# Dense filler products in the attention units, weights requested later, x loaded by 128 tokens, another order on VectorE

### Which function is being tuned?

```python
# r, k, v: (4 batches, 8 heads, 768 tokens, 48)
for t in range(S):
    kt, vt, rt = (k[:, :, t], v[:, :, t], r[:, :, t])
    cur = np.einsum('bhd,bhe->bhde', u[None] * kt, vt)
    y[:, :, t] = np.einsum('bhd,bhde->bhe', rt, state + cur)
    state = w[None, :, :, None] * state + np.einsum('bhd,bhe->bhde', kt, vt)
# x: y as (batch, token, 384)
h = np.maximum(x @ w_in, 0.0)                # 384 -> 1024
u, v = (h[..., :d_ff // 2], h[..., d_ff // 2:])
v_n = (v - mu) / np.sqrt(var + 1e-06)        # over 512
v_s = np.einsum('ts,bsd->btd', w_spatial, v_n) + b_spatial[None, :, None]
x = (u * v_s) @ w_out                        # 512 -> 384
# second network: relu(x @ w_in2), a convolution of 3 taps, h * sigmoid(conv), @ w_out2
```

### What does the change do?

TensorE gets products whose results nobody reads: ten before the first unit, six in each of the six lone units after its update, and two ahead of the next unit's coarse levels (all 128x128). The six loads of w1 begin with the second unit's turn of the queue instead of the start, and their split begins two units later; the last two pieces are split in the first woven batch. x is loaded in six pieces of 128 tokens per batch. SyncE waits in the woven batches until a unit's load has landed before it issues another, and spreads the stores of x2. VectorE carries the state of a unit on before it prepares the next levels, and places the first gate ahead of `prepare(b, 1)`. In the last batch of the first network one `u_tile` goes ahead of the first `out_tile`.

```diff
--- before.py
+++ after.py
@@ -30,6 +30,7 @@
 SLOTS = 2
 EPS = 1e-6
 WARM_UP = 10
+WARM_UNIT = (6, 2)
 PASSES = ((0, 0), (0, 1), (1, 0))
 
 
@@ -44,9 +45,9 @@
 PIECE2 = OFF2[-1] // PIECES2
 
 
-def keep_warm(pe, out, left, right):
-
-    for _ in range(WARM_UP):
+def keep_warm(pe, out, left, right, times=WARM_UP):
+
+    for _ in range(times):
         pe.matmul(out, left, right, start=True, stop=True)
 
 
@@ -237,28 +238,30 @@
                 sp.dma_start(y_pairs[par][:, :, bass.ds(n * C, C)],
                              y[ROW[par]:ROW[par] + D, k, :, :]).then_inc(y_stored[k], 16)
 
-        def load_x(b, h):
-
-            for k in range(2):
-                units = b * (NC // 2) + ((2, 1)[k] if h == 0 else NC // 2)
-                sp.wait_ge(y_stored[k], START + 32 * units)
-                sp.sem_inc(sp_held, 1)
+        def load_x(m):
+
+            b, i = divmod(m, NC)
+            h = i // (NC // 2)
+            sp.wait_ge(y_stored[m % 2], START + 32 * (m // 2 + 1))
             if b:
-                sp.wait_ge(xT_low, 2 * KX * b + (KX if h else -KX))
+                sp.wait_ge(xT_low, 2 * KX * (b - 1) + KX * (h + 1))
             else:
                 sp.wait_ge(wtok_ready, 1)
             sp.sem_inc(sp_held, 1)
-            sp.dma_start(x_in[:, :, h * HS:(h + 1) * HS], y_d.rearrange("(k p) t -> p k t", p=128)[
-                :, :, bass.ds(b * S + h * HS, HS)]).then_inc(x_loaded[h], 16)
-
-        def store_x2(b, h):
-
-            for j in range(KX):
-                sp.wait_ge(x2_low, KX + 2 * KX * b + KX * h + j + 1)
-                sp.sem_inc(sp_held, 1)
-                sp.dma_start(x2_d[bass.ds(b, 1), :, :, j, h * HS:(h + 1) * HS].rearrange(
-                    "o p a t -> p (o a) t").bitcast(fp32),
-                             x2s[:, j, :, :].bitcast(fp32)).then_inc(x2_stored[j], 16)
+            sp.dma_start(x_in[:, :, i * C:(i + 1) * C], y_d.rearrange("(k p) t -> p k t", p=128)[
+                :, :, bass.ds(m * C, C)]).then_inc(x_loaded[h], 16)
+
+        def x_landed(m):
+            b, i = divmod(m, NC)
+            sp.wait_ge(x_loaded[i // (NC // 2)], 16 * (NC // 2 * b + i % (NC // 2) + 1))
+
+        def store_x2(b, h, j):
+
+            sp.wait_ge(x2_low, KX + 2 * KX * b + KX * h + j + 1)
+            sp.sem_inc(sp_held, 1)
+            sp.dma_start(x2_d[bass.ds(b, 1), :, :, j, h * HS:(h + 1) * HS].rearrange(
+                "o p a t -> p (o a) t").bitcast(fp32),
+                         x2s[:, j, :, :].bitcast(fp32)).then_inc(x2_stored[j], 16)
 
         for k in range(2):
             sp.sem_inc(y_stored[k], START)
@@ -271,57 +274,71 @@
         sp.dma_start(mask[:, :], mask_d).then_inc(mask_in, 16)
         load_kr(1, 1)
         load_kv(1, 1)
-        load_w1(0)
-        sp.dma_start(bsp[:, :], bsp_d.to_broadcast([128, S])).then_inc(bias_in, 16)
-        sp.dma_start(convw[:, :, :], conv_d).then_inc(bias_in, 16)
         for n in range(NC):
             k = n % 2
-            if n + 1 < PIECES1:
-                load_w1(n + 1)
             sp.wait_ge(pair_done, START + n + 1)
             load_kr(n + 2, k)
             sp.wait_ge(y_done, START + n + 1)
             load_kv(n + 2, k)
+            if n:
+                load_x(n - 1)
             store_y(n, k)
-            if n == NC - 2:
-                load_x(0, 0)
-        load_x(0, 1)
+            if n:
+                load_w1(n - 1)
+        load_x(NC - 1)
+        load_w1(PIECES1 - 1)
+        sp.dma_start(bsp[:, :], bsp_d.to_broadcast([128, S])).then_inc(bias_in, 16)
+        sp.dma_start(convw[:, :, :], conv_d).then_inc(bias_in, 16)
 
         def batch(b):
-
             def first(i):
-                n, _, k = unit_of(b, i)
+                n, pair, k = unit_of(b, i)
                 if begun(b, i):
                     return
+                ahead = not final(b) and has_next(b, i)
+                if ahead and i:
+                    sp.wait_ge(y_done, START + n)
+                    load_kv(n + 1, 1 - k)
                 store_y(n - 1, 1 - k)
-                if i == 0:
-                    load_x(b, 1)
-                if not final(b) and has_next(b, i):
+                load_x(n - 1)
+                if ahead and i == 0:
                     load_kv(n + 1, 1 - k)
-                if i == 1 and b:
-                    store_x2(b - 1, 1)
 
             def third(i):
-                n, _, k = unit_of(b, i)
+                n, pair, k = unit_of(b, i)
                 if i + 2 < NC or has_next(b, NC - 1):
                     sp.wait_ge(pair_done, START + n + 1)
+                    sp.wait_ge(kv_in[1 - k], 16 * ((n + 1) // 2 + 1))
                     sp.sem_inc(sp_held, 1)
                     load_kr(n + 2, k)
 
+            def kr_landed(i):
+                n, pair, k = unit_of(b, i)
+                if i + 2 < NC or has_next(b, NC - 1):
+                    sp.wait_ge(kr_in[k], 16 * ((n + 2) // 2 + 1))
+
             first(0)
             if final(b):
-                store_x2(b - 1, 1)
+                x_landed(NC * B - 1)
+                store_x2(b - 1, 0, KX - 1)
+                for j in range(KX):
+                    store_x2(b - 1, 1, j)
                 return
             third(0)
+            if b:
+                kr_landed(0)
+                store_x2(b - 1, 0, KX - 1)
             for i in range(1, 4):
                 first(i)
                 third(i)
-            first(4)
-            load_x(b + 1, 0)
-            store_x2(b, 0)
-            third(4)
-            first(5)
-            third(5)
+                if b:
+                    kr_landed(i)
+                    store_x2(b - 1, 1, i - 1)
+            for i in range(4, NC):
+                first(i)
+                third(i)
+                kr_landed(i)
+                store_x2(b, 0, i - 4)
 
         for b in range(B):
             batch(b)
@@ -572,20 +589,22 @@
             place_pairs(b, 0)
             if not final(b):
                 inverse_root(b, 0)
+            carry_unit(b, 1)
             prepare(b, 0)
             statistics(b, 3)
-            carry_unit(b, 1)
             statistics(b, 4)
             statistics(b, 5)
             variance(b, 1)
             inverse_root(b, 1)
             place_coarse(b, 1)
             place_pairs(b, 1)
-            prepare(b, 1)
-            if b:
+            if final(b):
                 low_x2(b - 1, 1)
             gate(b, 0)
+            prepare(b, 1)
             carry_unit(b, 2)
+            if b and not final(b):
+                low_x2(b - 1, 1)
             gate(b, 1)
             place_coarse(b, 2)
             place_pairs(b, 2)
@@ -681,6 +700,9 @@
             ahead(b, 0)
             if b:
                 low_gated(b - 1, 7)
+            else:
+                for i in range(PIECES1 - 2, PIECES1):
+                    low_w1(i)
             for i in range(3):
                 low_vn(b, i)
             own(b, 1)
@@ -708,7 +730,8 @@
         for n in range(NC):
             apply_u(n, n % 2)
             scale_k(n + 1, (n + 1) // 2, (n + 1) % 2)
-            low_w1(n)
+            if n > 1:
+                low_w1(n - 2)
         for b in range(B - 1):
             batch(b)
         b = B - 1
@@ -774,17 +797,20 @@
             copy(y[:, k, :, :].rearrange("p h (x t) -> p x h t", x=2), src).then_inc(y_ready, 1)
 
         base(0, 0)
+        fade(0, 0, 0, start_ready, faded_early)
         for n in range(NC):
             k = n % 2
-            fade(n, k, 0, start_ready, faded_early)
-            high_w1(n)
             fade(n, k, 1, middle_ready, faded_late)
             base(n + 1, 1 - k)
+            if n + 1 < NC:
+                fade(n + 1, 1 - k, 0, start_ready, faded_early)
             evict_y(n, n // 2, k)
+            if n > 1:
+                high_w1(n - 2)
 
         def split_x(b, h):
 
-            act.wait_ge(x_loaded[h], 16 * (b + 1))
+            act.wait_ge(x_loaded[h], 16 * (NC // 2) * (b + 1))
             if b:
                 act.wait_ge(u_prod, NJ * b - (0 if h else QU))
             for j in range(KX):
@@ -854,6 +880,8 @@
         def batch(b):
             own(b, 0)
             relu_v(b, 0)
+            if b == 0:
+                high_w1(PIECES1 - 1)
             relu_v(b, 1)
             ahead(b, 0)
             relu_v(b, 2)
@@ -937,6 +965,7 @@
         split_x(0, 0)
         act.wait_ge(fn_loaded, START)
         act.activation(fn[:, 1:2], fn[:, 0:1], ACT.Sqrt)
+        high_w1(PIECES1 - 2)
         for b in range(B - 1):
             batch(b)
         last_one(B - 1)
@@ -968,10 +997,12 @@
                                 "p (n g) -> p n g", g=g), left, right, start=True, stop=True)
             return last
 
-        def coarse(n):
-
+        def coarse(n, warm_up=0):
+
+            pe.wait_ge(placed, len(PLACED) * n + 3)
+            pe.sem_inc(pe_held, 1)
+            keep_warm(pe, psum[:, LEVELS, 0:128], wtok[:, 0:128], wtok[:, 0:128], warm_up)
             pe.wait_ge(coarse_ready, n + 1)
-            pe.wait_ge(placed, len(PLACED) * n + 3)
```

(11 more changed lines are left out.)

### What does the profiler show before the change?

The page is one execution under the profiler, slowest core; times in us unless marked ns, Lnnn a source line. Parts: engine busy times, 40 slices in busy tenths (PEclk is TensorE's granted clock), DMA queues, the critical chain, the costliest instruction groups (busy, mean ns, idle before and its releaser), DMA issues. The chain is left out here.

```text
span 679.2 us, 21990 instructions
## 1 busy us (share of the span) xinstructions
PE 642.2 (95%) x9456; PEld 602.5 (89%) x9456; DVE 442.2 (65%) x782; ACT 284.3 (42%) x619; POOL 236.6 (35%) x198
## 2 busy tenths in 40 slices
PE   4889898999999899999899999998999999999998
PEld 4788777899987799987799989898999999999997
DVE  5756675666768656768756644323887777877874
ACT  3343434112235212224411315434755755665665
POOL 3546405221214323113422202465335434433433
PEclk9655597999999899999999999999999999999999
DMA  7455511224322423432133310600505105100101
GB/s 243 141 151 179 140 60 48 63 75 154 99 83 57 136 67 100 137 101 66 51 114 89 125 27 31 240 16 1 140 1 138 72 1 139 71 1 1 71 0 70
DMA packets 34999, 59.44 MB, mean 88 GB/s; under 512 B 2912, under 2 KB 27616, under 8 KB 34912
## 3 DMA queue, kind: packets, MB, share of 16 engines
q1 hardware_dynamic: 30208, 51.11, 24.0%
q0 software_dynamic: 4704, 7.08, 4.1%
HBM read 41.66 MB, written 16.52 MB: 86 GB/s over the span
## 5 line engine op out<-in xcount | busy, mean ns | idle before, releaser
L64 PE MATMUL psum<-w,vn 128*128 128x384 f32 x576 | 112.8, 346 | 5.9 <-DVE work L513 5.7
L1485 POOL TENSOR_TENSOR gated<-work,gated 128x383 fp32r<-128x383 f32 x64 | 77.1, 1224 | 117.9 <-ACT gated L1404 117.9
L64 PEld LDWEIGHTS psum<-w,vn 128*128 128x128 f32 x576 | 101.2, 192 | 8.6 <-DVE work L513 6.1
L412 DVE COPY_PREDICATED blocks<-mask,psum 128x256 f32<-128x256 int32 x96 | 49.1, 512 | 90.8 <-ACT blocks L727 47.8
L64 PE MATMUL acc<-w,gated 128*128 128x384 f32 x576 | 106.1, 338 | 0.4 <-POOL gated L1485 0.4
L64 PEld LDWEIGHTS acc<-w,gated 128*128 128x128 f32 x576 | 101.3, 188 | 0.8 <-POOL gated L1485 0.8
L966 PEld LDWEIGHTS psum<-lev 48*64 48x64 f32 x3840 | 75.4, 153 | 20.0 <-issue 18.9
L966 PE MATMUL psum<-lev 48*64 48x32 f32 x3840 | 82.4, 236 | 10.5 <-issue 5.1
L727 ACT ACTIVATE gated<-work 128x384 fp32r<-128x384 f32 x32 | 16.8, 524 | 134.0 <-DVE work L517 132.1
L1454 DVE SCALAR_TENSOR_TENSOR work<-hidden,convw,work 128x383 f32<-128x383 f32 x64 | 62.8, 982 | 3.2 <-ACT work L1387 3.0
L1461 DVE TENSOR_TENSOR work<-hidden,gate 128x383 f32<-128x383 f32 x64 | 35.7, 558 | 40.2 <-ACT gate L1396 39.8
(11 more groups left out here) (86 smaller groups left out, 996.9 us busy)
## 6 DMA issues: line engine op xcount, KB each, us to landing
kr<-in_kr SPq DMA_DIRECT2D x24, 448.0 KB, 4.0
kv<-in_kv SPq DMA_DIRECT2D x24, 416.0 KB, 3.8
w_raw<-in_w SPq DMA_DIRECT2D x10, 768.0 KB, 6.8
first_out<-x2s SPq DMA_DIRECT2D x18, 384.0 KB, 3.9
attention_out<-y SPq DMA_DIRECT2D x48, 96.0 KB, 2.2
x_in<-attention_out SPq DMA_DIRECT2D x8, 576.0 KB, 4.4
x_other<-first_out POOLq DMA_DIRECT2D x4, 1152.0 KB, 8.1
out_dram<-out SPq DMA_DIRECT2D x24, 192.0 KB, 2.0
```

Of the source, the lines that this page charges most:

```text
L64: last = pe.matmul(out, left(a, k), right(c, k), start=(first and k == ks[0] and n == 0), stop=(final and k == ks[-1] and n == 2))
L412: last = dve.copy_predicated(free(out, g, [(HP * W, 2), (2 * g, HP * W // (2 * g)), (1, g)]), free(mask[:, :], at, [(0, 2), (g, HP * W // ...
L1485: pool.tensor_tensor(gated[:, g % 2, 1, lo:hi], work[:, g % 2, lo:hi], gated[:, g % 2, 0, lo:hi].bitcast(fp32), ALU.subtract).then_inc(g_l ...
```

### How fast was the old version?

| what | value |
|---|---|
| median of 3 runs | 679.39 us (675.22 to 680.75) |
| the profiled execution's own time | 681.03 us |
| its span in the profile | 679.2 us |
| mean granted TensorE clock, share of full | 0.947 |
| TensorE busy | 642.2 us, 95% of the span |
| VectorE busy | 442.2 us, 65% |
| ScalarE busy | 284.3 us, 42% |
| GpSimd busy | 236.6 us, 35% |

### What was predicted before the run?

Up to about 90 us the prediction took TensorE at half clock as the limit. Gains summing to 15.5 us, less 1 us for weight splits moved into the first woven batch, led to 665 us, range 654 to 680 us.

### Faster or slower?

Run time went up by 3.2%.

The change made the kernel slower: 696.25 us median of 6 runs (695.09 to 697.2), against 678.87 us for the kernel before on the same chip. The ratio is 1.0315, with a 95% interval from 1.0269 to 1.0361.

The account below looks back on a forecast made before the run.

Parts of the forecast that it names:

- 1 us off: First woven batch: weight splits moved into it were to take 1 us off the summed gain.
- The strongest way to the other side: Six lone units: fillers leave the clock at half and lengthen each by 3 us, about 697 us; chance of slower 0.10.
- Full clock in the units: Lone units: fillers hold full clock, units take about 8 us; four give back 9 us, the first two perhaps 2 us.
- The weights requested later: Stall at 34 to 37 us: weights no longer crowd the first loads, giving some 2 us.
- The first dense products: Start of the first network's dense products: they begin at full clock, giving 2.5 us.
- The order on VectorE: Woven batches: the other order counts as nothing, because TensorE is nearly always busy there.

### Why was the prediction wrong?

**The main cause.** The change moved the high part of each weight piece on ScalarE from the middle of a lone unit to behind the eviction of its y. GpSimd works in program order, and its order has the low part of that piece ahead of scaling k and r by u for the next unit. So the scaling could not start before the old unit's end plus 1.5 us on ScalarE and 3.4 us on GpSimd, and TensorE's pair products waited for it: units so held took 16.2 to 16.4 us instead of 10.3 us. With the scaling put ahead of the split, and all else of the change kept, the kernel took 675.64 us instead of 696.25 us (ratio to the kernel before on the same chip 1.0044 instead of 1.0315). With that one ScalarE line moved in the kernel before, and nothing else, it took 706.7 us (ratio 1.0457). So the cause is shown from both sides.

**The step that failed.** The prediction counted the moved weight splits as "1 us off", and only those in the first woven batch. In the lone units, where it put the move at nothing, the move was worth some 18 us by the two ratios above. The diff had both facts: `high_w1(n - 2)` behind `evict_y`, and `low_w1(n - 2)` ahead of the next `apply_u`. The prediction priced the moved work alone; what it cost was the wait of the work that stood behind it in GpSimd's queue. GpSimd was busy only 11.23 of 20 us in such units before, which says nothing of when its next work may start.

**Slower by the stated time, not by the stated way.** The strongest way to the other side was given as 697 us: fillers that do not lift the clock and cost 3 us in each of six units. The time was 696.25 us, but without any filler the kernel still took 694.36 us, so meeting that figure was luck. The fillers ran mostly inside a wait that was there anyway: without them TensorE waited 5.02 to 5.03 us for the scaling in each of the three long units, with them 4.99, 2.41 and 2.06 us.

**Full clock in the units.** The prediction took 2.3 us a unit from full clock and expected the fillers to fit into free time. Once the order was mended, the kernel took 675.64 us with fillers and 677.15 us without; ratios to the kernel before are 1.0044 (0.9992 to 1.0096) and 1.0008 (0.9967 to 1.0049), no difference that can be measured. The fillers did raise the clock: its mean over an execution was 0.967 to 0.985 in the ten runs with them, 0.947 to 0.965 in the ten without. Where it held, a unit came near the 8 us that were forecast: 7.91 us in one execution, at a granted 1.00 (48.93 to 56.84 us), against 9.62 us for a unit at 0.50 without fillers. Two things ate the gain. The fillers stand on TensorE's path, six behind a unit's update and two ahead of the next coarse levels: 1.60 and 0.71 us a unit at full clock, 2.93 and 1.22 us at half, 4.15 us together where 3 us had been put down. And they do not hold the clock: in the same execution TensorE was busy 15.81 of 16 us, fillers among it, at a granted 0.50 (24 to 40 us), and the unit from 23.02 to 37.69 us took 14.7 us. The Trainium skill (TensorE: Matmul & The Clock Gate, What's actually happening) says that activity releases the throttle; the mean clocks of the runs agree, but those 16 us do not show which work would have raised it there.

**The weights requested later.** The prediction gave that 2 us, for a stall at 34 to 37 us. No run changes the requests alone, and the traces do not bear the term out. No bytes moved in that stall, which speaks against loads that crowd each other there. And with only VectorE's order in the woven batches changed, the lone units and the loads as before, TensorE was busy 2.57 us of those 3 us instead of 0.76 us: a second execution has no such stall. With the change but no fillers and the order mended, five lone units did take 46.8 us against 52.0 us before, of which the stalled unit is 2.9 us. The last two of the five went from 10.31 to 9.62 us each. There VectorE's update of the state had waited for ScalarE's fading of it, which the change puts ahead of the eviction of y; before, and without fillers and with the order mended:

```profile
59.29 0.35 DVE L430 TENSOR_TENSOR state<-faded,psum 112x192 f32<-112x192 f32 x1 [1.14 <-ACT faded L765]
...
53.41 0.35 DVE L447 TENSOR_TENSOR state<-faded,psum 112x192 f32<-112x192 f32 x1 [0.54 <-PE psum L1052]
```

That this brought the shorter units is read from the trace, not tested. Against it stood the wait ahead of the first dense products, 9.28 us instead of 1.82 us. In it the late request does show: ScalarE waited 1.84 us for a weight piece and split it (1.48 us) before it turned to x. The first dense product began at 79.07 us instead of 81.00 us, and in the kernel's time no gain can be measured.

**The first dense products.** They were to gain 2.5 us from full clock. They began at half clock again: the granted clock was 0.50 already in 88 to 96 us, with TensorE busy 7.72 of 8 us, and after that TensorE stood still for 7.95 us. VectorE's three subtractions for x took 6.26 us instead of 1.50: single ones 1468 to 3466 ns instead of 552 ns, while GpSimd ran the split (3.42 us) and two scalings (1.36 and 1.51 us). With the split made to wait for x, they took 1.50 us again and TensorE waited 3.48 us. This wait too comes from the place of the split: in the kernel before with that one ScalarE line moved, the subtractions took 6.26 us and TensorE waited 7.96 us. The Trainium skill (SBUF — State Buffer, Who interferes with whom) says that a VectorE instruction with two inputs in SBUF contends with a GpSimd instruction that reads SBUF, because its second input comes through a read port that the two share; the trace agrees, with the first subtraction at 3466 ns, begun 0.37 us after GpSimd's split of 3.42 us.

**The order on VectorE** was counted as nothing. The first woven batch took 101.6 to 104.1 us in the six profiles with the new order and 106.6 and 106.0 us in the two with the old one; but with the new order alone the kernel took 679.09 us, ratio 1.0058 (1.0013 to 1.0102). That it brings no gain held; what offsets the shorter stretch stays open. In the last batch of the first network the stretch to the end fell from 277.35 to 275.86 us, a gain the prediction did not count. The kernels that keep the order of before on TensorE there show 277.35 to 277.45 us (three profiles), those with the new one 275.8 to 275.9 us (five profiles).

### What carries over to other kernels?

When work is moved on one engine, look up who waits for it, and what stands behind that waiter in its own queue: an engine with much idle time still blocks everything after an instruction that waits. Price a move by the latest thing it must now wait for and by what queues behind it, not by its duration. A fill-in that runs inside a stall looks expensive in busy time and costs little (696.25 us with the fillers, 694.36 us without); take it out before blaming it.

### What did the runs show of the hardware that was not expected?

Filler products of 128x128 raised the granted clock in some units and not in others of the same execution: it was 0.50 in 24 to 40 us and 1.00 in 48 to 60 us, with TensorE busy 15.81 of 16 us and 11.67 of 12 us. At an equal mean clock of 0.967 a run of the kernel before took 668.68 us, and one with fillers and the order mended 679.99 us. VectorE subtractions of 552 ns took up to 3466 ns beside GpSimd's work, and 552 ns again once GpSimd's split was kept away.
